# A diagonal complex linear attention and two expert blocks: the attention is moved to a layout with rows on partitions throughout

### What is the reference?

```
B, H, S, D = 4, 8, 768, 48        # E = H * D = 384, 3072 tokens in all
mag = sqrt(a_re**2 + a_im**2);  scale = minimum(mag, 0.999) / (mag + 1e-6)
a_n = scale * (a_re + i a_im)                      # one complex factor per token, head and d
for t in range(S):                                 # state: D x D per head, complex
    state = a_n[t][:, None] * state + outer(k[t], v[t])
    y[t] = q[t] @ real(state)
x = y.reshape(B * S, E)
h = x @ w_in                                       # 384 -> 2048
g = where(h >= 1, h, where(h <= -1, 0, (h + 1)**2 / 4));  x = g @ w_out       # 2048 -> 384
xn = x / rms(x) * rms_g
out = (silu(xn @ w_gate) * (xn @ w_val)) @ w_out2  # 384 -> 1536 -> 384
```

### What does the change do?

The host now orders the tokens of each chunk by place (16 blocks of 8 tokens, all first tokens, then all second, and so on) and gives q and k with rows on partitions, v with tokens on partitions. The whole scan is on VectorE: seven stages along the blocks' places, four levels over the 16 block totals, a carry over the three chunks, and the product of the entering factors into the rows. q*p and k/p are formed with rows on partitions (`dve_products`), and 20 DMAs of SyncE's queue for each chunk restack them by heads (`sp_restack`) into a two-deep ring from which the scores are computed. Only k/p is transposed to tokens (KR, KI), for the state update; PRE, PIM, INV, QT and KT are gone. GpSimd cuts the low parts of all weights at the start and is idle in the loop. The scan's front (magnitude and scale) runs one step earlier than before, y1 has two buffers, the weights' stage four pieces for three, and the second block's first weight loads wait for the store of the seventh y1.

```diff
-LEVEL_LIST = [1, 2, 4, 8, 16]      # blocks of BLK = 12 tokens
+LEN = 8                            # NBL = 16 blocks in a chunk, G = 9 (row tile, chunk) groups
+USE_A = {3: [("A0", 0)], 5: [("ST", 0)], 6: [("KI", 1)], 7: [("A0", 1)], 9: [("ST", 1)], 10: [("KI", 2)],
+         11: [("A0", 2)], 13: [("ST", 2)]}
+USE_B = {1: [("KR", 0), ("KI", 0)], 3: [("A1", 0)], 4: [("Y", 0)], 5: [("KR", 1)], 6: [("YT", 0)], 7: [("A1", 1)],
+         8: [("Y", 1)], 9: [("KR", 2)], 10: [("YT", 1)], 11: [("A1", 2)], 12: [("Y", 2)], 13: [("YT", 2)]}
+PROD_SLOT = {0: 0, 4: 1, 8: 2}
+FRONT = {0: [("stage", 1)], 1: [("stage", 2)], 2: [("stage", 4)], 3: [("stage", 6)], 4: [("level", 1)],
+         5: [("level", 4)], 6: [("carry", 0), ("carry", 1)], 7: [("apply", 0)], 8: [("apply", 1)], 9: [("apply", 2)],
+         11: [("power", 0)], 14: [("invert", 0)]}
+BACK = {1: [("stage", 3)], 2: [("stage", 5)], 3: [("stage", 7)], 4: [("level", 2)], 5: [("level", 8)],
+        6: [("carry", 2)], 9: [("rows", 0)], 14: [("invert", 1)]}
+NEXT_FRONT = {11: [("sum", 0)], 13: [("scale", 0)], 14: [("scale", 2)]}
+NEXT_BACK = {13: [("scale", 1)], 15: [("normalise", 0)]}
+ROWS = [(k, max(0, h * D - k * P), h, max(0, k * P - h * D), min((h + 1) * D, (k + 1) * P) - max(h * D, k * P))
+        for k in range(KT) for h in range(H) if min((h + 1) * D, (k + 1) * P) > max(h * D, k * P)]
+N_RESTACK = 2 * len(ROWS)          # 20
...
+        def sp_restack(sp, s, par, c):
+            cp = (par * NCH + c) % 2
+            sp_wait(sp, prod_done, s * NCH + c + 1, passed)
...
+            for comp in range(2):
+                for k, p0, h, d0, n in ROWS:
+                    sp.dma_start(ring[comp * D + d0:comp * D + d0 + n, cp, :, h, :],
+                                 qkc[p0:p0 + n, comp::2, k, :]).then_inc(ring_loaded[cp], 16)
...
+        def dve_products(dve, s, par, c):
...
+            nc.vector.tensor_tensor(k, k, ip[par][:, 1, :, cut], ALU.mult).then_inc(scaled, 1)
+            nc.vector.tensor_tensor(qkc[:, 0:2, :, :], wide(q, 1, 2), xp[par][:, :, :, cut], ALU.mult)\
+              .then_inc(scaled, 1)
+            dve.wait_ge(scaled, 2 * (s * NCH + c) + 2)
+            nc.vector.tensor_tensor(qkc[:, 2:4, :, :], wide(k, 1, 2), xp[par][:, :, :, cut], ALU.mult)\
+              .then_inc(prod_done, 1)
...
+            elif kind == "stage":
...
+                cmul(dve, link, base + K_NORM + 4 * (j - 1), rows[:, :, :, j, :], dst,
+                     [wide(rows[:, c, :, j - 1, :], 1, 2) for c in range(2)], *spares([G, NBL]))
...
-            if kind in ("PRE", "PIM", "INV"):
-                src = ip[par] if kind == "INV" else xp[par]
...
+            if kind in ("KR", "KI"):
...
+                if kind == "KR":
+                    pe.wait_ge(prod_done, s * NCH + c + 1)
                 for k in range(KT):
...
-            elif kind in ("QT0", "QT1", "KT0", "KT1"):
...
             elif kind in ("A0", "A1"):
-                wait(pe, act_took, s * NA + ACT_AT[("KT" + kind[1], c)] + 1)
+                if kind == "A0":
+                    pe.wait_ge(ring_loaded[cp], 16 * N_RESTACK * ring_count(s, par, c))
...
@@ in the second block's loads
                 sp.wait_ge(up_done, (STEPS - 1) * NF1)
+                sp.wait_ge(y1_stored, 16 * STEPS)
                 second.sp_gain(sp)
                 load_up(sp, 0, N_UP)
```

More of the change, by code:

```diff
@@ L47 @@
 SAFE_POWER = 1e-18
[L58 to L70, removed]
+LAG = 3
+USE_A = {3: [("A0", 0)], 5: [("ST", 0)], 6: [("KI", 1)], 7: [("A0", 1)], 9: [("ST", 1)], 10: [("KI", 2)],
+         11: [("A0", 2)], 13: [("ST", 2)]}
@@ L71 @@
+USE_B = {1: [("KR", 0), ("KI", 0)], 3: [("A1", 0)], 4: [("Y", 0)], 5: [("KR", 1)], 6: [("YT", 0)], 7: [("A1", 1)],
+         8: [("Y", 1)], 9: [("KR", 2)], 10: [("YT", 1)], 11: [("A1", 2)], 12: [("Y", 2)], 13: [("YT", 2)]}
+USES = [u for i in range(NF1) for u in USE_A.get(i, []) + USE_B.get(i, [])]
 NU = len(USES)
+assert NU == 7 * NCH and NU % 3 == 0
 USE_AT = {u: n for n, u in enumerate(USES)}
-ON_DVE = ("PRE", "PIM", "INV", "A0", "A1", "ST", "YT")
-ON_ACT = ("QT0", "QT1", "KT0", "KT1", "Y", "YT")
@@ L75 @@
[L75 to L80, removed]
-ND, NA = len(DVE_AT), len(ACT_AT)
[L83 to L86, removed]
+ON_DVE = ("A0", "A1", "ST", "YT")
+ON_ACT = ("KR", "KI", "Y", "YT")
+DVE_AT = {u: n for n, u in enumerate([u for u in USES if u[0] in ON_DVE])}
@@ new lines @@
+NEXT_FRONT = {11: [("sum", 0)], 13: [("scale", 0)], 14: [("scale", 2)]}
+NEXT_BACK = {13: [("scale", 1)], 15: [("normalise", 0)]}
+POWER_SLOT, ROOT_SLOT, LOG_SLOT, EXP_SLOT = 10, 11, 12, 13
+ALL_PIECES = ([("stage", j) for j in range(1, LEN)] + [("level", d) for d in LEVELS]
+              + [("carry", m) for m in range(NCH)] + [("apply", 0), ("apply", 1), ("apply", 2), ("rows", 0)])
+K_NORM = 4
+K_LEVELS = K_NORM + 4 * (LEN - 1)
+K_CARRY = K_LEVELS + 4 * len(LEVELS)
+K_APPLY = K_CARRY + 4 * NCH
@@ L95 @@
 LAST_SQUARE, LAST_ROOT = 10, 12
-LEVEL_LIST = [1, 2, 4, 8, 16]
[L98 to L122, removed]
+FIRST_CUTS = 8
+LATE_CUTS = {0: (8, 10), 2: (10, 12), 4: (12, 14), 6: (14, 16)}
+N_CONST = 6
 def wait(eng, sem, value):
@@ L260, in first_phase @@
             up_stage = over.enter_context(nc.sbuf_tensor(f"{tag}_up_stage", [P, 3, 2 * GT], F32))
+        with ExitStack() as over:
+            y1_sb = []
+            for i in range(2):
+                y1_sb.append(over.enter_context(nc.sbuf_tensor(f"{tag}_y1_sb{i}", [P, KT, GT], F32)))
+                over.enter_context(nc.sbuf_tensor(f"{tag}_y1_gap{i}", [P, KT, GT], F32))
         x_hi, x_lo = zip(*[(sb(f"x_hi{i}", [P, KT, GT], F32R), sb(f"x_lo{i}", [P, KT, GT], F32R))
                            for i in range(2)])
-        work = sb("work", [P, LAG + KT, GT])
-        ramp, y1_sb = work[:, 0:LAG, :], work[:, LAG:, :]
+        with ExitStack() as over:
+            stage = over.enter_context(nc.sbuf_tensor(f"{tag}_stage", [P, 4, 2 * GT], F32))
+        ramp = sb("ramp", [P, LAG, GT])
         g_hi, g_lo = sb("g_hi", [P, LAG, GT], F32R), sb("g_lo", [P, LAG, GT], F32R)
@@ L448, in pool_step, with ring_count @@
-        def pool_step(pool, moe, att, scan, par):
-            if scan is not None:
-                for i in range(NF1):
-                    pool_scan_slot(pool, scan, par, i)
-            if fast and att is None:
+                sp_wait(sp, prod_done, (s - 1) * NCH, passed)
+            sp.dma_start(xp[par][:, :, :, :].rearrange("p c k t -> p c (k t)"),
+                         aP[bass.ds(s, 1), :, :, :].rearrange("o c p f -> p (o c) f")).then_inc(a_loaded[par], 16)
+        def ring_count(s, par, c):
+            return sequence(s, par) * NCH + (par * NCH + c) // 2 + 1
@@ new lines, in sp_qk_load @@
+        def sp_qk_load(sp, s, par, c):
+            n = s * NCH + c
+            if not (isinstance(s, int) and s == 0 and c == 0):
+                before = (s, par, c - 1) if c > 0 else (s - 1, 1 - par, NCH - 1)
+                cp = (before[1] * NCH + before[2]) % 2
+                sp_wait(sp, ring_loaded[cp], 16 * N_RESTACK * ring_count(*before), passed)
+                sp_wait(sp, use_done, before[0] * NU + USE_AT[("KI", before[2])] + 1, passed)
+            sp.dma_start(qkc[:, 1:4:2, :, :].rearrange("p z k t -> p z (k t)"),
+                         qkP[bass.ds(n, 1), :, :, :].rearrange("o z p f -> p (o z) f")).then_inc(qk_loaded, 16)
@@ new lines, in sp_step @@
+        def sp_step(sp, moe, att, scan, nxt, par):
+            if att is not None:
+                for c in range(NCH):
+                    sp_restack(sp, att, 1 - par, c)
+                    if c + 1 < NCH:
+                        sp_qk_load(sp, att, 1 - par, c + 1)
+                        sp_v_load(sp, att, 1 - par, c + 1)
+                if nxt is not None:
+                    sp_scan_load(sp, nxt, 1 - par)
+                if scan is not None:
+                    sp_qk_load(sp, scan, par, 0)
+                    sp_v_load(sp, scan, par, 0)
@@ L453, in pool_step @@
+        def pool_step(pool, moe, att, scan, nxt, par):
+            if fast and moe is not None and att is None:
                 cut_up_lo(nc.gpsimd, pool, 0, N_UP_POOL)
@@ L505, in act_step @@
                 act.wait_ge(use_done, STEPS * NU)
-                act.wait_ge(pool_link, STEPS * POOL_CHAIN)
             for i in range(NF1):
-                uses = SLOT_USES[i] if att is not None else []
-                for use in uses[:1]:
-                    act_take(act, att, 1 - par, use)
+                if att is not None:
+                    for use in USE_A.get(i, []):
+                        if use[0] in ON_ACT:
+                            act_take(act, att, 1 - par, use)
                 if moe is not None:
@@ L516, in act_step, with act_scan_slot @@
                     act_last(act, i)
-                if scan is not None and i == LOG_SLOT:
-                    act_power_log(act, scan, par)
-                for use in uses[1:]:
-                    act_take(act, att, 1 - par, use)
+                if att is not None:
```

(113 more changed lines are left out.)

563 lines of the change are left out of this document (234 added, 329 removed).

### Where does the old version spend its time?

How to read it: one execution, slowest core, us unless ns; L and a number is a source line. 1 busy time by engine, 2 the same in 40 slices (tenths; PEclk the granted TensorE clock), 3 DMA queues, 4 the chain that set the end, 5 groups by cost and what they waited for, 6 DMA issues and landing times.

```text
span 1359.6 us, 19500 instructions
## 1 busy us (share of the span) xinstructions
PE 1174.3 (86%) x7058; PEld 1140.4 (84%) x7058; DVE 765.6 (56%) x1366; ACT 566.8 (42%) x919; POOL 409.7 (30%) x658
## 2 busy tenths in 40 slices
PE   0027899899899898998999998899999999999997
PEld 0026798888889888888988997799999999999997
DVE  5996379588488698497696333453233332332421
ACT  6224344634535635535635435543333233232321
POOL 4775156266066084084172005300000000000000
PEclk9995698898898998988987999899999999999999
DMA  4022101101101002002000004310110101000000
GB/s 174 0 81 69 55 18 51 38 19 53 37 19 53 36 19 69 19 19 71 35 19 35 19 1 143 120 35 1 36 35 0 35 0 35 35 0 18 1 18 19
DMA packets 18436, 52.22 MB, mean 38 GB/s; under 512 B 1714, under 2 KB 7858, under 8 KB 18354
## 3 DMA queue, kind: packets, MB, share of 16 engines
q1 hardware_dynamic: 17202, 46.41, 10.5%
q10 hardware_dynamic: 1152, 4.72, 0.9%
HBM read 41.68 MB, written 9.44 MB: 38 GB/s over the span
## 4 chain that ended last, share of the span: by engine, by line
PE 59%; DVE 24%; issue 7%; ACT 6%; DMA 1%; DVEq 1%; POOL 0%; ACTq 0%; SPq 0%
PE f_acc L1233 11%; PE att L1252 11%; PE f_up L1252 11%; PE f_acc L855 8%; PE f_up L844 7%; DVE f_tmp L426 4%; DVE f_tmp L427 4%; DVE f_xp L430 2%; DVE f_g_lo L647 2%; PE att L813 2%; PE att L823 2%; DVE f_xp L429 2%; PE att L827 2%; PE att L821 2%; DVE f_work L642 1%
## 5 line engine op out<-in xcount | busy, mean ns | idle before, releaser
L855 PE MATMUL f_acc<-f_g_hi,f_wo_hi 128*128 128x384 f32 x384 | 158.4, 413 | 36.1 <-DVE f_g_lo L647 35.5
L1214 DVE TENSOR_TENSOR f_work<-f_work,att 128x384 f32<-128x384 f32 x96 | 53.2, 554 | 223.7 <-PE att L1252 198.4
L479 ACT ACTIVATE f_g_hi<-f_work 128x384 fp32r<-128x384 f32 x128 | 66.6, 521 | 227.1 <-DVE f_work L642 226.1
L855 PE MATMUL f_acc<-f_g_lo,f_wo_hi 128*128 128x384 f32 x384 | 138.2, 360 | 0.0
L855 PE MATMUL f_acc<-f_g_hi,f_wo_lo 128*128 128x384 f32 x384 | 138.1, 360 | 0.0
L844 PE MATMUL f_up<-f_x_hi,f_wi_hi 128*128 128x384 f32 x384 | 136.2, 355 | 1.4 <-DVE f_work L642 1.4
L844 PE MATMUL f_up<-f_x_lo,f_wi_hi 128*128 128x384 f32 x384 | 133.0, 346 | 0.0
L844 PE MATMUL f_up<-f_x_hi,f_wi_lo 128*128 128x384 f32 x384 | 132.6, 345 | 0.0
L647 DVE TENSOR_TENSOR f_g_lo<-f_work,f_g_hi 128x384 fp32r<-128x384 f32 x128 | 105.8, 826 | 45.8 <-ACT f_g_hi L479 43.0
L855 PEld LDWEIGHTS f_acc<-f_g_hi,f_wo_hi 128*128 128x128 f32 x384 | 79.5, 207 | 45.5 <-DVE f_g_lo L647 44.8
L1153 POOL TENSOR_TENSOR s_sq<-s_sq 128x384 f32<-128x384 f32 x8 | 8.1, 1013 | 362.3 <-ACT s_sq L1161 362.3
(11 more groups left out here) (126 smaller groups left out, 3080.8 us busy)
## 6 DMA issues: line engine op xcount, KB each, us to landing
f_tok<-qkv SPq DMA_DIRECT2D x24, 576.0 KB, 3.7
f_xp<-aT SPq DMA_DIRECT2D x16, 576.0 KB, 4.9
y<-f_work ACTq DMA_DIRECT2D x8, 576.0 KB, 2.8
s_y_in<-y SPq DMA_DIRECT2D x8, 576.0 KB, 4.1
outT<-s_out_sb SPq DMA_DIRECT2D x8, 576.0 KB, 3.0
f_work<-w_in SPq DMA_DIRECT2D x8, 384.0 KB, 3.2
f_work<-w_out SPq DMA_DIRECT2D x8, 384.0 KB, 3.2
f_up_stage<-w_gate SPq DMA_DIRECT2D x6, 384.0 KB, 3.4
```

The lines of the kernel that those rows point to most:

```text
L479: nc.scalar.activation(g_hi[:, i % LAG, :], ramp[:, i % LAG, :], ACT.Copy).then_inc(g_hi_done, 1)
L855: last = nc.tensor.matmul(acc[k][:, :], w[:, i, k * P:(k + 1) * P], x[:, i % LAG, :], start=(i == 0 and w is wo_hi and x is g_hi), stop=(i ...
L1214: nc.vector.tensor_tensor(silu[:, i % LAG, :], silu[:, i % LAG, :], ps_val[i % 2][:, :], ALU.mult)\
```

### How fast was the old version?

| | before |
|---|---|
| measured time, median of 3 | 1360.11 us |
| the profiled execution: own time, span | 1361.14 us, 1359.6 us |
| busy: PE, DVE, ACT, POOL | 1174.3, 765.6, 566.8, 409.7 us |
| 200 to 291 us: PE, DVE, ACT, POOL busy in 91 us | 81.99, 69.30, 45.89, 42.35 us |
| the same stretch: granted TensorE clock, DMA | 0.91, 40 GB/s |
| 807 to 1360 us: PE busy in 553 us, clock | 529.95 us, 0.99 |

### What was expected?

TensorE, busy 82 of 91 us, was taken as the main bound, waiting otherwise for chains of small VectorE work. From 1360 us, minus 63 (loop), minus 18 (start), plus 5 (later weight loads) gave 1284 us, range 1232 to 1345.

### What happened to the run time?

The kernel now needs 8.4% more time.

The changed kernel takes 1472.96 us (median of four runs, 1470.28 to 1477.05) against 1358.14 us for the kernel before on the same chips. The ratio is 1.0843, with an interval of 1.080 to 1.0886: 8.4% slower. The profiled execution's span is 1473.0 us, at a mean granted TensorE clock of 0.918.

What follows compares the result with a forecast made beforehand.

Steps and rivals of the forecast that it cites:

- The step that failed: In the loop, 60 small restacking transfers a step stay off the path if each chunk's twenty land within three slots, some 15 us.
- The way of ending slower that was named: Restack queue at 1 us a transfer: twenty overrun three slots by about 8 us, 168 us in all, 1452 us; slower 0.11.
- the 0.11 chance: The forecast's chance that the whole kernel ends slower, beside 0.86 faster and 0.03 within 0.5%.
- The gain in the loop: First expert block's seven steps: 7 us of TensorE work and 2 us of its waits saved in each, 63 us.
- Seven us of TensorE's work: In each loop step, removed transposes, about 2.3 us a chunk, save TensorE 7 us.
- 2 us of its waits: In each of seven loop steps, TensorE waits 2 us less for VectorE, whose work comes in fewer, larger pieces.
- VectorE's load: In the loop, VectorE stays at about 70 us of a step, in fewer and larger pieces with less waiting.
- GpSimd's leaving speeds it: In the loop, VectorE's subtraction falls from 825 to 551 ns with GpSimd idle, giving back 4.4 us a step on this line.
- the 18 us: At the start, one long VectorE scan replaces a scan interleaved with many transposes, perhaps 18 us gained.
- The 5 us for the later weight loads: At the last step, the second block's weights load later, a cost of about 5 us.

### Why was the prediction wrong?

The prediction was 1284 us, faster by 76, and the kernel took 1472.96 us, slower by 115.

**The cause of the loss is the number of DMA issues on one queue.** The restack by heads sends twenty transfers a chunk from SyncE's queue. Each takes 0.60 us to issue, 0.64 us apart, and the last lands 2.0 us after its issue, so the scores can start some 14.5 us after the products. With the same bytes in five transfers, which put them in wrong places of the ring but leave all other work as it is, the kernel took 1329.83 us, 143 us less, and with the twenty split over SyncE's and GpSimd's queues 1359.61 us, 113 us less. TensorE's recorded wait for the ring went from 157.1 us to 22.5 and 55.4. Sending the pieces through HBM, with five transfers and twice the bytes, took 1372.66 us, so bytes aren't it either.

**The step that failed** put the restacking transfers "off the path if each chunk's twenty land within the roughly three slots between its products and its use, some 15 us". The transfers took about those 15 us (14.4 to 15.7 from products to scores in the loop). The slots didn't give them. I had divided a step's time by its 16 slots (97.7 / 16, some 6 us a slot), as if each lasted the same. But the down matmuls lag by three slots, so slots 0 to 2 hold little but nine up matmuls each, about 2 us, and TensorE reached the first chunk's scores 3 to 7 us after its products had ended. For the second and third chunk of a step the cover was 9 to 12 and 12 us. The waits were the rest, 9.9, 5.1 and 3.0 us in the mean of four steps, 18 us a step, and 157 in all with the start. With the twenty transfers as they are and the scores two slots later the kernel took 1412.78 us, 60 less: part of the cover was there to be had by the schedule.

**The way of ending slower that was named was the right mechanism, and its time came close by luck.** It was a queue too slow for its slots, at 1 us an issue: 168 us on top of 1284, so 1452 us against 1473 measured. An issue cost 0.64 us, and the cover was shorter than the 15 us assumed; together they cost 143 us, not 168. The other 46 us are gains that didn't come: with five transfers a chunk, where 22.5 us of the ring waits were left, the kernel took 1330 us and not 1284. That way deserved far more than the 0.11 chance: the transfer's issue time stood in no row read, and the cover could have been read from the three slots' matmuls.

**The gain in the loop was 39 us of the 63 forecast.** Seven us of TensorE's work and 2 us of its waits were forecast for each of seven steps. With five transfers a chunk, which takes most of the queue's waits away, the seven steps came to 39 us less than before. It isn't even over them: the second to the fifth took 93.5 us in the mean against 98.1 before, 4.6 us less where 9 were forecast, and the sixth, the last with a scan, took 81.7 against 96.2. In the second to the fifth TensorE was busy 5.3 us less, at a clock of 0.905 against 0.92, so the transposes were sized nearly right. But it was idle 10.6 us a step, against 9.8 before: the 2 us of shorter waits didn't come. In the sixth step VectorE was busy 14.5 us less than before, as much as the step was shorter.

**VectorE's load came out below the estimate, and its weight was not seen.** VectorE was estimated at 70 us a step, as before; it had been 73 and became 64.5. That GpSimd's leaving speeds it (825 to 551 ns for the subtraction) was right, with 553 ns measured. How much that is worth was underrated. With GpSimd multiplying tiles of its own for 46 or 68 us a step (46 is what it had before the change), the five-transfer kernel lost 57 or 92 us. Steps grew from 93.5 to 104 and 109 us, while VectorE's busy time in a step grew from 64 to 72 and 76 us. So an engine about 70% busy lengthened the step by more than its own work grew, and the waits of TensorE that grew were for VectorE. Part of the loss came by way of the clock: it fell from 0.905 to 0.84 and 0.82, and the same matmuls kept TensorE busy 6.8 and 9.3 us longer a step; its idle time grew by 3.8 and 6.4 us. What the clock would have been without the waits isn't shown.

**The start gave nothing of the 18 us.** In the changed kernel the first expert block began 16 us later than before. SyncE held the first restack back behind its weight loads until 86.1 us, though the products were done at 79, and the last four of those loads had waited 37.6 us for GpSimd's cuts. TensorE waited 20.0, 7.2 and 5.5 us for the first three rings. With five transfers a chunk the block began at 154.8 us, as before at 155.5. VectorE was as busy as before from 20 to 80 us (57.6 and 56.7 of 60 us): the scan had fewer pieces, and GpSimd's cutting of all the weights beside it stretched a multiply of 288 elements to 852 ns, from 451 in the loop. Even with the cuts moved behind the scan the block began at 152.7 us. What holds it at about 152 us stays open. VectorE's next scan is a candidate that no run tested: VectorE was busy 38.5 of the 40 us from 80 to 120 us.

**The 5 us for the later weight loads were right.** From the seventh y1 copy to the eighth it was 69.2 us before, 74.5 in the changed kernel and 73.6 with five transfers a chunk. SyncE's queue stood 34.1 us until y1's store had landed, and ScalarE waited 8.0 us for the first of those weights in place of 3.3.

**A version that beats both.** The change is worth having once its queue is halved: ten transfers of a chunk each from SyncE and GpSimd, the first chunk's products at the end of the step before, and the start's restack put ahead of the last weight loads took 1325.97 us, 0.9765 of the kernel before (0.9731 to 0.9799).

### What carries over to other kernels?

Count the DMA issues of a queue between a producer and its consumer, and multiply by the time of one issue. Here 20 x 0.64 us plus a 2.0 us landing mattered, and neither bytes nor bandwidth did; if the product exceeds the cover, merge the transfers, or split them over queues of engines that are idle. Read the cover from what the waiting engine really executes in those slots, not from the mean length of a slot, for a software pipeline's first slots are emptier. Where an engine's work stands in every slot's chain, contention on it can lengthen the kernel long before that engine is full: here it was about 70% busy.

### What was not expected of the hardware?

The issue time hardly followed the transfer. Pieces of 16, 32 and 48 KB between SBUF partitions had medians of 602, 602 and 600 ns, larger ones of 64 and 288 KB 714 and 633 ns, and a load of 384 KB from HBM 380 ns.

Issues from GpSimd's queue took 566 ns, and the small transfers landed in 2.0 us from either queue. They left VectorE's multiply of 288 elements at 451 ns, while GpSimd's own multiplies stretched it to as much as 723 in the loop.

VectorE's subtraction with two SBUF operands took 825 ns beside a working GpSimd and 553 beside an idle one, but its operation with one operand in PSUM took 550 to 552 ns in both cases. The Trainium skill, "SBUF — State Buffer", section "SBUF: two separate sides", says that a VectorE operation with two SBUF inputs and a GpSimd operation that reads SBUF exclude each other for a whole instruction. These rows agree with it.

TensorE's score matmuls had a median of 421 ns in the changed kernel, where each chunk's first came after a wait for the ring, and 275 ns with five transfers a chunk; all of them together took 74.9 us against 56.0. Right behind a wait of 10.1 us the granted clock was 0.50 (533.6 to 537.6 us), and at 540 to 545 us it was 1.00 again. Over the steps it was 0.84 to 0.87, against 0.88 to 0.94. So the wait was paid a second time, in the matmuls right behind it.
